# Eight passes of attention with fp32 operands in place of high and low parts

## The diff under test

In passes 0 to 7 (PLAIN = 8, the first two chunks' share of passes) the scores, memory and value products take the fp32 operands themselves, in one fp32 product each in place of three (value products: one of the plain 128 columns in place of two, since V's high and low parts lay side by side in the weights). In them the high and low parts of q, k, phi, M, V and of the transposed probabilities are not made. The four copies and four differences of the transposed probabilities become one copy of 640 elements on ScalarE and one on VectorE; the two heads' outputs add up in one bank, with zeros in the other half of V's columns, and are copied out by one instruction. q and k have a second buffer in these passes. In the opening, two weight blocks are copied and split by one instruction of 1024 elements in place of two of 512. The scale -1/8 moves from q to the row maximum (and the mask changes sign).

```diff
-                for step, (qt, kt) in enumerate(((Qh, Kh), (Qh, Kl), (Ql, Kh))):
+                steps = [(q_place(n), k_place(n))] if n < PLAIN else [(Qh, Kh), (Qh, Kl), (Ql, Kh)]
+                for step, (qt, kt) in enumerate(steps):
                     for h in range(2):
                         r = slice(D * h, D * h + D)
...
             def scores(n):
-                pe.wait_ge(q_lo, n + 1)
-                pe.wait_ge(k_lo, n + 1)
+                if n < PLAIN:
+                    pe.wait_ge(q_in[odd(n)], loads(n))
+                    pe.wait_ge(k_in[odd(n)], loads(n))
...
+                steps = [(mraw, phi)] if n < PLAIN else [(Mh, Fh), (Mh, Fl), (Ml, Fh)]
...
+            def plain_values(b):
+
+                pe.wait_ge(v_in, 16 * b + 16)
+                pe.wait_ge(v_zero, 1)
+                vs = vraw[:, :, :, :, :].rearrange("p j h a d -> p (j h a d)")
+                for h in range(2):
+                    pe.wait_ge(pt_lo if h else pt_hi, weights_before(b) + 1)
+                    for j, src, cols, col in PLAIN_VALUES:
+                        v0 = 4 * D * j + D + D * h
+                        last = pe.matmul(At[:, 2, col:col + cols], vs[:, v0:v0 + P], PT[:, h, src:src + cols],
+                                         start=(h == 0 and j == 0), stop=(h == 1 and j == len(PLAIN_VALUES) - 1))
+                last.then_inc(pv_done, 1)
...
+            def plain_weights(b):
+                sc.wait_ge(t_done, turned_before(b) + 1)
+                after(sc, pv_done, values_before(b))
+                sc.activation(PT[:, 0, 0:2 * PLAIN_COLS].rearrange("p (a c) -> p a c", a=2), At[:, 2:4, 0:PLAIN_COLS], ACT.Copy).then_inc(pt_hi, 1)
...
             def opening(n):
...
                 memory_out(front)
                 if back is not None:
                     sums_out(back)
-                    weights_high(back, 0)
-                    weights_high(back, 1)
-                k_high(front + 1)
-                q_high(front + 1)
+                    plain_weights(back)
                 exps(front, 0)
                 phi_exponent(front + 1)
-                exps(front, 1)
                 if last is not None:
                     split_slot(last)
-                f_high(front + 1)
-                m_high(front + 1)
-                if back is not None:
-                    values_part(back)
+                exps(front, 1)
+
+            def split_unit(u):
+                f = slice(2 * u, 2 * u + 2)
+                sc.wait_ge(wb_in[0][u], 16)
+                sc.activation(WBh[:, f, :].rearrange("p a m -> p (a m)"), WBraw[:, f, :].rearrange("p a m -> p (a m)"), ACT.Copy).then_inc(wb_hi, 2)
+                sc.wait_ge(wa_in[0][u], 16)
+                sc.activation(WAh[:, f, :, :].rearrange("p a j m -> p (a j m)"), WAraw[:, f, :, :].rearrange("p a j m -> p (a j m)"), ACT.Copy).then_inc(wa_hi, 2)
...
+            def plain_weights(b):
+                ve.wait_ge(t_done, turned_before(b) + 2)
+                after(ve, pv_done, values_before(b))
+                ve.tensor_copy(PT[:, 1, 0:2 * PLAIN_COLS].rearrange("p (a c) -> p a c", a=2), At[:, 0:2, 0:PLAIN_COLS]).then_inc(pt_lo, 1)
+
+            def plain_sum(b):
+                ve.wait_ge(pv_done, values_before(b) + 1)
+                after(ve, tail_stored, 16 * b)
+                after(ve, x_lo, b)
+                ve.tensor_copy(xt[:, x_place(b)], At[:, 2, 0:QL[part(b)]]).then_inc(x_sum, 1)
```

More of the change, by code:

```diff
@@ L49 @@
 PT_COLS = 1024
+PLAIN_COLS = 320
+PLAIN_VALUES = [(0, 0, 320, 0), (1, 384, 192, 128), (2, 576, 64, 256)]
 VALUES = [
@@ L67, in tiles_before, with split_before, turned_before, weights_before @@
     return sum(2 * NT[part(i)] for i in range(n))
+def split_before(n):
+    return max(0, n - PLAIN)
+def turned_before(n):
+    return 2 * min(n, PLAIN) + 4 * split_before(n)
+def weights_before(n):
+    return min(n, PLAIN) + 4 * split_before(n)
+def values_before(n):
+    return min(n, PLAIN) + 2 * split_before(n)
 def sent_before(n):
@@ L135, in build @@
         act, Gl = low("Gl", [P, 2, 2 * C])
-        Qh, Kh, Fh = sb("Qh", [P, QL[0]], F32R), sb("Kh", [P, S], F32R), sb("Fh", [P, QL[0]], F32R)
+        qraw_odd, Qh = low("Qh", [P, QL[0]])
+        kraw_odd, Kh = low("Kh", [P, S])
+        Fh = sb("Fh", [P, QL[0]], F32R)
         qraw, Ql = sb("qraw", [P, QL[0]]), sb("Ql", [P, QL[0]], F32R)
@@ L144, in build @@
         prob = sb("prob", [P, 2, 2, P_COLS])
-        PTh, PTl = sb("PTh", [P, 2, PT_COLS], F32R), sb("PTl", [P, 2, PT_COLS], F32R)
+        PT, PTh = low("PTh", [P, 2, PT_COLS])
+        PTl = sb("PTl", [P, 2, PT_COLS], F32R)
         mem = sb("mem", [P, 2, 2, QL[0]])
@@ L194, in score_bank, with q_place, odd, loads @@
             return bank.rearrange("p a c -> p (a c)")
+        def q_place(n):
+            return qraw_odd if odd(n) else qraw
+        def odd(n):
+            return n % 2 if n < PLAIN else 0
+        def loads(n):
+            return 16 * (n // 2 + 1 if n < PLAIN else n - PLAIN // 2 + 1)
+        def k_place(n):
+            return kraw_odd if odd(n) else kraw
         def x_place(n):
@@ L364, in both_heads @@
                 q0 -= BASE[part(n)]
[L365 removed]
+                steps = [(q_place(n), k_place(n))] if n < PLAIN else [(Qh, Kh), (Qh, Kl), (Ql, Kh)]
+                for step, (qt, kt) in enumerate(steps):
                     for h in range(2):
                         r = slice(D * h, D * h + D)
[L368 to L369 removed]
+                        last = pe.matmul(score_bank(n, h)[0:rows, col:col + keys], qt[r, q0:q0 + rows], kt[r, k0:k0 + keys],
+                                         start=(step == 0), stop=(step == len(steps) - 1))
                 return last
             def scores(n):
[L373 to L374 removed]
+                if n < PLAIN:
+                    pe.wait_ge(q_in[odd(n)], loads(n))
+                    pe.wait_ge(k_in[odd(n)], loads(n))
+                else:
+                    pe.wait_ge(q_lo, split_before(n + 1))
+                    pe.wait_ge(k_lo, split_before(n + 1))
                 if n < OTHER_BANKS:
@@ L389, in memory @@
                 ql = QL[part(n)]
-                pe.wait_ge(m_lo, n + 1)
-                pe.wait_ge(f_lo, n + 1)
-                for step, (mt, ft) in enumerate(((Mh, Fh), (Mh, Fl), (Ml, Fh))):
+                if n < PLAIN:
+                    pe.wait_ge(mz_in, 16 * n + 16)
+                    pe.wait_ge(phi_done, n + 1)
+                else:
+                    pe.wait_ge(m_lo, split_before(n + 1))
+                    pe.wait_ge(f_lo, split_before(n + 1))
+                steps = [(mraw, phi)] if n < PLAIN else [(Mh, Fh), (Mh, Fl), (Ml, Fh)]
+                for step, (mt, ft) in enumerate(steps):
                     for h in range(2):
                         r = slice(D * h, D * h + D)
-                        last = pe.matmul(At[:, h, 0:ql], mt[r, :], ft[r, 0:ql], start=(step == 0), stop=(step == 2))
+                        last = pe.matmul(At[:, h, 0:ql], mt[r, :], ft[r, 0:ql], start=(step == 0), stop=(step == len(steps) - 1))
                 last.then_inc(mem_done, 1)
@@ L445, in slot @@
                 if k == 5 and back is not None:
-                    values(back)
+                    plain_values(back) if back < PLAIN else values(back)
             def hidden(U, a):
@@ L591, in slot @@
                     phi_exponent(coming)
-                if k == 4 and coming is not None:
+                if k == 4 and split_next:
                     k_high(coming)
-                if k == 6 and back is not None:
+                if k == 6 and back is not None and back >= PLAIN:
                     values_part(back)
-                if k == 6 and coming is not None:
+                if k == 6 and split_next:
                     f_high(coming)
@@ L763, in slot @@
                     split_slot(last)
-                if k in (3, 4) and back is not None:
+                if k == 4 and back is not None and back < PLAIN:
+                    plain_weights(back)
+                if k in (3, 4) and back is not None and back >= PLAIN:
                     weights_low(back, k - 3)
@@ L790, in opening, with lay_gates, split_unit @@
                 if back is not None:
-                    values_sum(back)
+                    plain_sum(back)
+            def lay_gates():
+                ve.wait_ge(gates_exp, 1)
+                ve.tensor_scalar(gates[:, 1, :], gates[:, 1, :], 1.0, None, ALU.add).then_inc(gates_ready, 1)
+                ve.wait_ge(gates_ready, 1)
+                ve.reciprocal(gates[:, 1, :], gates[:, 1, :]).then_inc(gates_ready, 1)
+                ve.wait_ge(gates_ready, 2)
+                ve.tensor_scalar(gates[:, 0, :], gates[:, 1, :], -1.0, 1.0, ALU.mult, ALU.add).then_inc(gates_ready, 1)
+                ve.wait_ge(gates_ready, 3)
+                by_pair = gates[:, :, :].rearrange("p s (a h) -> p s a h", h=2)
+                ve.tensor_copy(rn_gate[:, :, 0:2], by_pair[:, 0, :, :]).then_inc(gates_laid, 1)
```

(11 more changed lines are left out.)

175 lines of the change are left out of this document (89 added, 86 removed).

## What the kernel has to compute

```python
scores = scale * np.matmul(q, k.transpose(0, 1, 3, 2))
scores = np.where(causal, -1000000000.0, scores)
scores = scores - scores.max(-1, keepdims=True)
a = np.exp(scores)
a /= a.sum(-1, keepdims=True) + 1e-09
local = np.matmul(a, v)
...
q_p = phi(q)                                   # x if x > 0 else exp(x) - 1, plus 1
mem_ret = np.einsum('bhsd,bhde->bhse', q_p, M_prev)
mem_norm = np.einsum('bhsd,bhd->bhs', q_p, z_prev)[..., None] + 1e-06
mem_out = mem_ret / mem_norm
g = 1.0 / (1.0 + np.exp(-beta))[None, :, None, None]
return (g * mem_out + (1 - g) * local)
...
h = x @ w_in                                   # first layer: 512 -> 2048
g = np.where(pos, h, np.where(neg, 0.0, (h + beta) ** 2 / (4.0 * beta)))
return g @ w_out                               # 2048 -> 512
...
h = x @ w_in                                   # second layer
g = np.maximum(0.01 * h, h)
return g @ w_out
```

## Baseline

| | |
|---|---|
| time, median of 3 | 1077.95 us |
| profiled execution: time | 1078.23 us |
| profiled execution: span | 1076.4 us |
| mean granted TensorE clock | 0.976 |
| TensorE matmul busy | 1037.2 us (96%) |
| ScalarE busy | 564.2 us (52%) |
| GpSimd busy | 461.0 us (43%) |
| VectorE busy | 426.6 us (40%) |
| chain that ended last, share of TensorE | 87% |

### One profiled run, no edit

How to read it: one execution, slowest core, us unless ns; L and a number is a source line. 1 busy time by engine, 2 the same in 40 slices (tenths; PEclk the granted TensorE clock), 3 DMA queues, 4 the chain that set the end, 5 groups by cost and what they waited for, 6 DMA issues and landing times.

```text
span 1076.4 us, 20163 instructions
## 1 busy us (share of the span) xinstructions
PE 1037.2 (96%) x7840; PEld 972.2 (90%) x7840; DVE 426.6 (40%) x1125; ACT 564.2 (52%) x1296; POOL 461.0 (43%) x440
## 2 busy tenths in 40 slices
PE   4779999999999999999999999999999999999998
PEld 4668989999999999999999999999999999999997
DVE  6866655464555555555541136311111111111111
ACT  7867877777676767767653356322222222222221
POOL 4857665564646454454632238422222222222221
PEclk9568999999999999999999999999999999999999
DMA  4644222232323222322211055110100101001000
GB/s 144 157 150 128 58 71 60 53 90 59 82 70 71 73 63 64 88 63 56 77 37 41 1 177 177 40 40 1 40 15 25 40 1 40 11 29 40 1 20 20
DMA packets 88607, 66.55 MB, mean 62 GB/s; under 512 B 53824, under 2 KB 78016, under 8 KB 88512
## 3 DMA queue, kind: packets, MB, share of 16 engines
q1 hardware_dynamic: 88512, 65.26, 21.9%
HBM read 54.53 MB, written 10.63 MB: 61 GB/s over the span
## 4 chain that ended last, share of the span: by engine, by line
PE 87%; ACT 3%; DVE 3%; issue 2%; DMA 2%; POOL 2%; SPq 0%; POOLq 0%; ACTq 0%; DVEq 0%
PE Hp L460 13%; PE Hp L461 12%; PE Hp L462 12%; PE Yp L477 6%; PE Yp L483 6%; PE Yp L484 6%; PE Yp L485 6%; PE Yp L478 6%; PE Yp L479 5%; PE At L421 5%; PE At L410 4%; PE At L368 3%; PE At L395 1%; DMA qraw<-qq 1%; ACT prob L507 1%
## 5 line engine op out<-in xcount | busy, mean ns | idle before, releaser
L954 POOL TENSOR_TENSOR Gl<-Gl_raw,Gh 128x512 fp32r<-128x512 f32 x144 | 193.5, 1344 | 433.7 <-ACT Gh L660 433.4
L460 PE MATMUL Hp<-Xh,WAh 128*128 128x256 f32 x1152 | 332.4, 289 | 6.9 <-DVE Xl L800 6.6
L461 PE MATMUL Hp<-Xl,WAh 128*128 128x256 f32 x1152 | 327.1, 284 | 0.0
L462 PE MATMUL Hp<-Xh,WAl 128*128 128x256 f32 x1152 | 326.9, 284 | 0.0
L460 PEld LDWEIGHTS Hp<-Xh,WAh 128*128 128x128 f32 x1152 | 221.8, 193 | 14.7 <-DVE Xl L800 8.3
L461 PEld LDWEIGHTS Hp<-Xl,WAh 128*128 128x128 f32 x1152 | 222.0, 193 | 2.7
L462 PEld LDWEIGHTS Hp<-Xh,WAl 128*128 128x128 f32 x1152 | 221.8, 193 | 0.0
L812 DVE TENSOR_TENSOR Gl_raw<-Hp,Gl_raw 128x512 f32<-128x512 f32 x72 | 49.8, 692 | 314.6 <-ACT Gl_raw L652 314.6
L477 PE MATMUL Yp<-Gh,WBh 128*128 128x256 f32 x576 | 170.6, 296 | 0.6 <-POOL Gl L954 0.5
L652 ACT ACTIVATE Gl_raw<-Hp 128x512 f32<-128x512 f32 x72 | 43.1, 599 | 243.5 <-PE Hp L462 243.5
L478 PE MATMUL Yp<-Gl,WBh 128*128 128x256 f32 x576 | 163.1, 283 | 0.0
(11 more groups left out here) (100 smaller groups left out, 1744.3 us busy)
## 6 DMA issues: line engine op xcount, KB each, us to landing
WAl_raw<-w_in SPq DMA_DIRECT2D x16, 512.0 KB, 4.9
WBl_raw<-w_out SPq DMA_DIRECT2D x16, 512.0 KB, 5.0
bc<-rn_scratch SPq DMA_DIRECT2D x32, 160.0 KB, 3.1
Vs_raw<-vv SPq DMA_DIRECT2D x16, 320.0 KB, 3.4
yT_scratch<-xraw SPq DMA_DIRECT2D x9, 512.0 KB, 3.8
kraw<-kk SPq DMA_DIRECT2D x16, 288.0 KB, 3.9
xraw<-yT_scratch SPq DMA_DIRECT2D x9, 512.0 KB, 3.8
bc<-rn_scratch SPq DMA_DIRECT2D x32, 128.0 KB, 2.9
```

Of the source, the lines that this page charges most:

```text
L460: pe.matmul(h, WAh[:, f, j, :], Xh[:, c % 2, j, :], start=(j == 0), stop=False)
L461: pe.matmul(h, WAh[:, f, j, :], Xl[:, c % 2, j, :], start=False, stop=False)
L462: last = pe.matmul(h, WAl[:, f, j, :], Xh[:, c % 2, j, :], start=False, stop=(j == DT - 1))
L954: gp.tensor_tensor(Gl[:, U % 2, :], act[:, U % 2, :], Gh[:, U % 2, :].bitcast(F32), ALU.subtract).then_inc(g_lo, 1)
```

## Measured

Run time went down by 0.86%.

The changed kernel takes 1069.38 us, the median of 4 runs (1067.21 to 1070.99), against 1078.36 us of the kernel before in the same series (1077.94 to 1079.41). The ratio is 0.9914 with a 95% interval of 0.9894 to 0.9934: 9 us or 0.9% faster. A second series with the unchanged text of the changed kernel gave 1069.72 against 1077.15 us, 0.9937 (0.9921 to 0.9952), 7.4 us. The gain lies between 7 and 9 us. The profiled execution of the changed kernel took 1070.99 us, with a span of 1069.2 us.

The account below looks back on a forecast made before the run. The prediction took a loop over all engines to bound the opening and TensorE the rest. It summed 15 + 2 - 4 = 13 us saved, so 1065 us, range 1056 to 1074.

Parts of the forecast that it names:

- gave the opening 17 us: Opening, passes 0 to 4: 15 us saved over five passes, and about 2 more in the first pass.
- charged 4 us for the passes after it: Passes 5, 6 and 7, under the MoE units: 1.3 us each for fp32 products, 4 us in all.
- The opening is bound by a loop over all engines.: Passes 0 to 4, run alone: a loop over all engines sets the pass, 12.0 us; TensorE binds the rest.
- scores, memory, transposes, copy, values in a row: Opening passes after the change: this sequence is what stays, put at 9 us a pass.
- 15 us for five passes.: Passes 0 to 4: each falls from 12.0 to 9 us, so five save 15 us.
- 2 us for the first pass.: First pass: no splits ahead of its scores, about 2 us more saved.
- The second buffer for q and k takes the load off the loop.: Opening passes: a second buffer takes the load of q and k off the loop; no separate size given.
- 1.3 us for each fp32 pass under the feed-forward units: Passes 5, 6 and 7: fp32 products charged 1.3 us each, as transposes may run faster than products.
- the forecast's estimate by the four passes was 4/3: Scores and memory products: by the skill's four passes they would take 4/3 of their time, values twice theirs.
- At the transposes' price one fp32 product in place of three would cost nothing.: TensorE's products: fp32 transposes cost 1.4 times an fp32r product per column, at which the replacement would cost nothing.
- Nothing for waits that go away after the opening.: After the opening: TensorE taken as the bound, busy 97% at full clock from 120 to 200 us; no gain counted.
- The way to the other side, half clock through the opening.: Opening: TensorE's longer fp32 chain at half clock fills 12 us, nothing saved, about 1082 us; slower given 0.08.

## Review

### Why the prediction was right in direction and range, and where its sum was off

The kernel became 9 us faster (7.4 in a second series); 13 us were forecast, with a range that holds the result. The main cause of the gain is that the splits of attention operands left ScalarE, VectorE and GpSimd in the first eight passes. It works in two places: the first five passes, which run by themselves, ended 6.0 us earlier (scores of pass 5 at 55.06 against 61.01 us), and in pass 6 TensorE no longer waited 2.2 us for low parts and no longer ran 6 us at a clock of 0.53 after that, together 4.4 us. Pass 5, pass 7 and a clock drop at the second chunk of the feed-forward layer took 3.1 us back, which leaves 7.3 us between the two traces. For the first five passes this cause is what is left when the other parts are taken back: with narrow weight splits the scores of pass 5 started at 55.11 us, with a single buffer for q and k at 56.30 us.

That the number came so close is in part luck. The forecast gave the opening 17 us, and it gave 6; it charged 4 us for the passes after it, and they gained 1.3 us. An error of 11 us and one of 5 us the other way make up the 13 us forecast against the 7 to 9 measured.

- **The opening is bound by a loop over all engines.** Right for the kernel before: its chain of waits runs over ScalarE's and VectorE's copies, exponentials and low parts, and in the last pass also over the load of q and k, 12.0 us in a turn. The step that failed is the next one, that after the change only "scores, memory, transposes, copy, values in a row" stay, 9 us a pass. It left out the trip of the softmax sums through DRAM. Measured were 10.6 us, and there the chain of waits is that trip: GpSimd scales, ScalarE copies the memory product and then the sums, the sums go to DRAM (2.6 us) and come back spread over the partitions (4.2 us), and GpSimd scales again. The two DMA trips and their issue are 7.9 of the 10.6 us. The work taken off ScalarE paid only until this trip, just below it, became the limit: 1.4 us of 12.0, where 3 were counted on. No run shortened the trip by itself, so that it sets the length alone is read from the trace and not shown; the third buffer, below, says that other limits lie close by.
- **15 us for five passes.** This is the term that was mis-sized: 3.7 us (from the first scores to those of pass 5, 51.4 against 55.0 us). 5 us of the error is that the sum took all five passes at 12.0 us before the change, when they took 55.0 together; 6.4 us is that they took 51.4 after it, and not 45. Halving the bytes of four weight loads left passes 3 and 4 at 10.3 and 10.6 us. A third buffer for the memory products, which takes away the wait that closes the loop, left the time as it was (1068.82 us), since then the weight splits of VectorE and GpSimd ran at the same time (3.38 us on VectorE instead of 1.21) and other waits took over.
- **2 us for the first pass.** Right: its scores start 2.3 us earlier.
- **The second buffer for q and k takes the load off the loop.** Right: with one buffer the kernel took 1072.56 us, about 3 us more.
- **1.3 us for each fp32 pass under the feed-forward units.** Close: 1.08 us (17.60 against 16.52 us for a pass without waits). The Trainium skill (FP8 and Floating Point Precision, TensorE Precision Notes) gives a true fp32 product four passes. The trace agrees for the value products: 1152 columns in 2.09 us are 4.4 cycles of 2.4 GHz a column. But the fp32r products they replace took 1.5 cycles a column (2304 in 1.40 us; the ones of 64 columns took 0.08 us each, three times their columns), so the values took 1.5 times as long and not twice. Scores took 1.27 times as long (1.43 against 1.13 us) and memory 1.17 times (0.74 against 0.63), where the forecast's estimate by the four passes was 4/3.
- **At the transposes' price one fp32 product in place of three would cost nothing.** A misreading. The forecast took 0.47 us for an fp32r product of 320 columns (the one at 49.44 us) and found transposes 1.4 times as dear a column. The 0.47 us overlap with the next product, which starts 0.26 us later (line below). By starts, six transposes of 128 columns took about 1.5 us and 320 columns 0.26 us, which is 2.4 times a column; the fp32 value products took 3 times (4.4 against 1.5 cycles). It was right to charge more than this reading gave; the 1.3 us itself came from no row.
- **Nothing for waits that go away after the opening.** The sum had no such term. It went by the busy share after 120 us and not by pass 6, where the kernel before lost 5 us in the trace. With the fp32 operands in six passes instead of eight the kernel took 1074.66 us, 3 to 6 us more: ScalarE, VectorE and GpSimd still split weights of the first layer until 128 us, and with the attention splits of passes 6 and 7 beside them TensorE waited again, mainly in pass 8. With twelve it took 1072.36 us, so of the three eight is the best.
- **The way to the other side, half clock through the opening.** It didn't come: the granted clock rose, from 0.67 to 0.83 both from 40 to 50 and from 50 to 60 us.

The line on the fp32r product, of the kernel before:

```profile
49.70 0.47 PE L368 MATMUL Hp<-Kh,Ql 64*128 64x320 f32 x1
```

The wide copies and splits of the weights, another part of the change, bring nothing: with two of 512 elements each the kernel took 1070.05 us beside 1069.72.

What stays open: which limit, once the loop of the sums is cut, holds the pass at 11 us, since VectorE's weight split beside GpSimd's, the way of the norms and the order of the one queue weren't told apart; and why the same waits of TensorE (2.0 us at the second chunk, 2.2 us in pass 6 of the kernel before) are followed by a clock drop in some executions and not in others.

The sums, less than 3 KB, took 2.6 us to land. The Trainium skill (DMA: Bandwidth & Descriptors, Anatomy of one DMA) puts about 2.0 us of fixed time, whatever the size, on a DMA that GpSimd issues; these were issued by the sync engine, so they are no test of it, and took a little more.

### What to carry to other kernels

Where a stage is a loop over several engines, follow one full turn from an event to its next occurrence and add up the turn, DMA trips and queue order included, before crediting work taken off an engine; only work that lies in the turn shortens it. And follow the second-longest turn too: it is the floor on which the work taken away stops paying. Look for the short waits of TensorE where it is the bottleneck, and price them with the stretch of lower clock that may follow: here 2.2 us of waits cost 5 us in one execution and 2.2 in another. Taking work off the helper engines by a dearer product on TensorE pays while those engines are late (here passes 0 to 7) and costs its price after, 1.1 us a pass here, less what waits it still removes.

### What the runs showed of the hardware

- An fp32 product appears as two instructions in the trace. In the value products it takes 4.4 cycles a column at full clock (2.09 us for 1152 columns).
- A small store issued behind 1 MB of loads is late, the more so the closer it follows them. From the end of its issue to the issue that waits for it 4.8 to 5.1 us went by when it left less than 0.1 us behind the loads, 3.7 us when it left 1.1 us behind, and 2.9 us when it left 2.4 us behind. With half of the loads' bytes left out, the 5.1 us became 3.4.
- Moving the spread of the sums ahead of the cutting of the norms in the same in-order queue, and ScalarE's copy of the sums ahead of that of the memory product, made the kernel 13 us slower (1083.07 us); the second of the two alone changed nothing (1069.92 us).
- Two splits of 1024 elements, 1.21 us on VectorE and 2.35 us on GpSimd when they run apart, took 3.38 and 2.50 us together. The wait falls on VectorE.
- After waits of TensorE of 0.63 and 1.57 us within 3 us the granted clock was 0.53 for the next 6 us in one execution; after waits of 0.64 and 1.58 us in the same place it stayed at 1.00 in another.
